# The output projection in three fp32r passes, its input and weights split in two on the chip

**Profile.** How to read it: one execution, slowest core, us unless ns; L and a number is a source line. 1 busy time by engine, 2 the same in 40 slices (tenths; PEclk the granted TensorE clock), 3 DMA queues, 4 the chain that set the end, 5 groups by cost and what they waited for, 6 DMA issues and landing times.

```text
span 510.7 us, 6386 instructions
## 1 busy us (share of the span) xinstructions
PE 463.8 (91%) x2486; PEld 412.2 (81%) x2486; DVE 254.0 (50%) x441; ACT 197.6 (39%) x410; POOL 103.9 (20%) x89
## 2 busy tenths in 40 slices
PE   4928568899999999999999999999999999999997
PEld 4807257788799799898799799898799799889996
DVE  1492674746643365746643365746643365642100
ACT  3564256435521434435521334435521334541111
POOL 3246326432000011432000011422000011540000
PEclk9967698899999999999999999999999999999999
DMA  7743321100000400100000400200000000000000
GB/s 194 180 155 116 114 62 28 44 1 0 16 1 0 104 1 1 58 1 0 16 2 1 102 1 1 58 1 0 17 0 2 15 1 0 16 1 15 2 15 16
DMA packets 16355, 17.34 MB, mean 34 GB/s; under 512 B 9727, under 2 KB 13763, under 8 KB 16325
## 3 DMA queue, kind: packets, MB, share of 16 engines
q1 hardware_dynamic: 16325, 16.93, 11.7%
HBM read 14.70 MB, written 2.23 MB: 33 GB/s over the span
## 4 chain that ended last, share of the span: by engine, by line
PE 81%; DVE 8%; ACT 6%; issue 2%; POOL 2%; DMA 1%; SPq 0%; ACTq 0%; DVEq 0%
PE spatial L833 40%; PE front L833 20%; PE hidden L833 20%; DVE early L656 3%; DMA stream<-qT 1%; POOL v_lo L274 1%; DVE early L668 1%; DVE stream L689 1%; ACT early L366 1%; ACT vn L435 1%; DVE early L667 1%; ACT h_hi L413 0%; ACT u_hi L403 0%; DVE stream L658 0%; DVE stream L693 0%
## 5 line engine op out<-in xcount | busy, mean ns | idle before, releaser
L833 PE MATMUL spatial<-w_hi,v_hi 128*128 128x362 f32 (+1 forms) x384 | 134.6, 350 | 4.1 <-POOL v_lo L274 4.0
L833 PE MATMUL spatial<-w_lo,v_hi 128*128 128x362 f32 (+1 forms) x384 | 126.3, 329 | 0.0
L833 PE MATMUL spatial<-w_hi,v_lo 128*128 128x362 f32 (+1 forms) x384 | 126.0, 328 | 0.0
L833 PEld LDWEIGHTS spatial<-w_hi,v_hi 128*128 128x128 f32 x384 | 72.8, 190 | 13.3 <-POOL v_lo L274 6.6
L833 PEld LDWEIGHTS spatial<-w_lo,v_hi 128*128 128x128 f32 x384 | 72.9, 190 | 3.0
L833 PEld LDWEIGHTS spatial<-w_hi,v_lo 128*128 128x128 f32 x384 | 72.6, 189 | 0.0
L753 DVE TENSOR_TENSOR late<-spatial,late 128x362 f32<-128x362 f32 (+1 forms) x48 | 25.2, 533 | 69.2 <-ACT late L459 60.7
L254 POOL TENSOR_TENSOR u_lo<-stream,u_hi 128x362 fp32r<-128x362 f32 (+1 forms) x12 | 11.2, 936 | 220.6 <-ACT u_hi L403 220.6
L274 POOL TENSOR_TENSOR v_lo<-vn,v_hi 128x512 fp32r<-128x512 f32 x32 | 41.1, 1285 | 60.6 <-ACT v_hi L450 60.6
L459 ACT ACTIVATE late<-hidden 128x362 f32<-128x362 f32 (+1 forms) x48 | 22.7, 474 | 68.8 <-PE hidden L833 68.7
L732 DVE BATCH_NORM_STATS2 bst<-vn 128x6 f32<-128x512 f32 x36 | 24.9, 693 | 33.0 <-ACT vn L435 33.0
(11 more groups left out here) (159 smaller groups left out, 843.8 us busy)
## 6 DMA issues: line engine op xcount, KB each, us to landing
late<-wT SPq DMA_DIRECT2D x8, 544.0 KB, 3.6
early<-kT SPq DMA_DIRECT2D x4, 544.0 KB, 4.2
stream<-qT SPq DMA_DIRECT2D x4, 544.0 KB, 4.0
v_sb<-vN SPq DMA_DIRECT2D x8, 256.0 KB, 4.8
out<-late SPq DMA_DIRECT2D x8, 181.0 KB, 1.9
ds_sb<-dft_s SPq DMA_DIRECT2D x1, 1164.5 KB
out<-late SPq DMA_DIRECT2D x4, 182.0 KB, 1.9
late<-wT SPq DMA_DIRECT2D x2, 272.0 KB, 3.9
```

Of the source, the lines that this page charges most:

```text
L833: return nc.tensor.matmul(out, lhsT, rhs, start=start, stop=stop)
```

**Old kernel.**

| | before |
|---|---|
| median of 3 runs | 512.08 us |
| the profiled execution's span | 510.7 us |
| TensorE matmuls busy | 463.8 us, 91% of the span, 2486 instructions |
| VectorE / ScalarE / GpSimd busy | 254.0 us / 197.6 us / 103.9 us |
| chain that ended last, by engine | PE 81%; DVE 8%; ACT 6%; issue 2%; POOL 2%; DMA 1% |
| matmuls of the projection | 96 records, 31.2 us busy, 468 ns mean |
| mean granted TensorE clock | 0.970 |

**Task.**

```python
# _moe2_ref, per batch: x is [1088, 128], w_in [128, 1024], w_spatial [1088, 1088], w_out [512, 128]
h = np.maximum(x @ w_in, 0.0)
u, v = (h[..., :d_ff // 2], h[..., d_ff // 2:])
v_n = (v - mean(v)) / np.sqrt(var(v) + 1e-06)
v_s = np.einsum('ts,bsd->btd', w_spatial, v_n) + b_spatial[None, :, None]
gated = u * v_s
return gated @ w_out
```

**Patch.**

`w_out` is loaded into a raw tile (placed over `v_lo`, which is not yet in use) and split once into `wo_hi` by ScalarE and `wo_lo` by GpSimd. Each gated tile is copied by ScalarE into `g_hi` (`g_round`), GpSimd writes `g_lo` (`g_rest`), and `project` uses three fp32r matmuls for each of four tiles. VectorE may overwrite a gated tile once its rest has been taken. In TensorE's order `project(s, 0)` and `project(s, 1)` stand later. Buffers get explicit addresses.

```diff
-        wo_sb = sb("wo_sb", [P, K2, DM])
+        wo_sb = [sb(f"wo_{x}", [P, K2, DM], F32R) for x in ("hi", "lo")]
+        wo_raw = sb("wo_raw", [P, K2, DM], over="v_lo")
+        g_part = [sb(f"g_{x}", [P, K2, CW], F32R) for x in ("hi", "lo")]
@@ sync
-            sp.dma_start(wo_sb[:], w_out.rearrange("(k p) d -> p k d", p=P)).then_inc(ld_const, 16)
+            sp.dma_start(wo_raw[:], w_out.rearrange("(k p) d -> p k d", p=P)).then_inc(ld_wo, 16)
@@ gpsimd
+            def g_rest(b, c, d):
+                i = (b * NC + c) * K2 + d
+                tn = CHUNKS[c][1]
+                pool.wait_ge(g_rounded, i + 1)
+                pool.tensor_tensor(g_part[1][:, d, 0:tn], gT[:, d, 0:tn], g_part[0][:, d, 0:tn].bitcast(F32),
+                                   ALU.subtract).then_inc(g_split, 1)
@@ scalar
+            def g_round(b, c, d):
+                i = (b * NC + c) * K2 + d
+                tn = CHUNKS[c][1]
+                act.wait_ge(gate_done, i + 1)
+                if d == 0 and (b or c):
+                    act.wait_ge(out_done, b * NC + c)
+                act.activation(g_part[0][:, d, 0:tn], gT[:, d, 0:tn], ACT.Copy).then_inc(g_rounded, 1)
@@ scalar, body: between q_round(b, 0) and q_round(b, 1)
-                    for d in range(K2):
-                        gate_u(s, 0, d)
+                    gate_u(s, 0, 0)
+                    gate_u(s, 0, 1)
+                    g_round(s, 0, 0)
+                    gate_u(s, 0, 2)
+                    g_round(s, 0, 1)
+                    gate_u(s, 0, 3)
+                    g_round(s, 0, 2)
+                    g_round(s, 0, 3)
@@ scalar, body: before query(b, 1, 0) of batch 0
+                        act.wait_ge(ld_wo, 16)
+                        act.activation(wo_sb[0][:], wo_raw[:], ACT.Copy).then_inc(raw_rounded, 1)
@@ vector, gate
-                if d == 0 and (b or c):
-                    dve.wait_ge(out_done, b * NC + c)
+                if b or c:
+                    dve.wait_ge(g_split, i - K2 + 1)
@@ tensor, project
+                if i == 0:
+                    pe.wait_ge(raw_split, 4)
                 for d in range(K2):
-                    pe.wait_ge(gate_done, i * K2 + d + 1)
-                    last = mm(XP[1][:, 0:tn], wo_sb[:, d, :], gT[:, d, 0:tn], d == 0, d == K2 - 1)
+                    pe.wait_ge(g_split, i * K2 + d + 1)
+                    last = three(XP[1][:, 0:tn], [w[:, d, :] for w in wo_sb], [g[:, d, 0:tn] for g in g_part],
+                                 d == 0, d == K2 - 1)
@@ tensor, body
                 if not front:
-                    mix(1, 0, 0, 1)
+                    mix(1, 0)
                     project(s, 0)
-                    mix(1, 0, 1, 9)
...
                     query(b, 1, 0)
+                    query(b, 1, 1)
+                    mix(1, 0, 2, 4)
                     if b:
                         project(s, 0)
-                    query(b, 1, 1)
-                    mix(1, 0, 2, 4)
                     numden(b, 0)
...
-                mix(2, 0, 0, 5)
+                mix(2, 0, 0, 7)
                 if do_spatial:
                     project(s, 1)
-                mix(2, 0, 5, 9)
+                mix(2, 0, 7, 9)
```

More of the change, by code:

```diff
@@ L3 @@
 from contextlib import ExitStack
+import math
 F32 = mybir.dt.float32
@@ L30 @@
 BONE = 96
+SCRATCH = 1024
+BASE = SCRATCH + 128
 def mixer_kernel(nc, qT, kT, vN, wk, wq, dft_s, cos_d, sin_d, center, w1, w2, w_in, wT, b_sp, w_out, out):
@@ L35, in mixer_kernel, with sb @@
     with ctx:
-        def sb(name, shape, dt=F32):
-            return ctx.enter_context(nc.sbuf_tensor(name, shape, dt))
+        place = {"end": BASE}
+        def sb(name, shape, dt=F32, over=None):
+            size = -(-4 * math.prod(shape[1:]) // 32) * 32
+            place[name] = place["end"] if over is None else place[over]
+            if over is None:
+                place["end"] += size
+            return nc.alloc_sbuf_tensor_at(name, shape, dt, offset=place[name])
         def sem(name):
@@ L111, in mixer_kernel @@
             raw_split u_rounded u_split h1_done h1_rounded h1_split h1_used x1_done x2_rounded x2_split v_proj v_relu
-            stats_done std_v vn_done v_rounded v_ready s_done u_proj u_relu gate_done out_done out_copied stored
+            stats_done std_v vn_done v_rounded v_ready s_done u_proj u_relu gate_done out_done out_copied stored g_rounded g_split ld_wo
             dve_chain"""
@@ L120, in mixer_kernel @@
          h1_used, x1_done, x2_rounded, x2_split, v_proj, v_relu, stats_done, std_v, vn_done, v_rounded, v_ready,
-         s_done, u_proj, u_relu, gate_done, out_done, out_copied, stored, dve_chain) = [sems[n] for n in names.split()]
+         s_done, u_proj, u_relu, gate_done, out_done, out_copied, stored, g_rounded, g_split, ld_wo,
+         dve_chain) = [sems[n] for n in names.split()]
         ld_w = [ld_w0, ld_w1]
@@ L233, in _ @@
             pool.wait_ge(setup, 8)
-            for n, (raw, parts) in enumerate(((wq_raw, wq_sb), (wi_raw, wi_sb), (w2_raw, w2_sb))):
+            for n, (raw, parts) in enumerate(((wq_raw, wq_sb), (wi_raw, wi_sb), (w2_raw, w2_sb), (wo_raw, wo_sb))):
                 pool.wait_ge(raw_rounded, n + 1)
-                pool.tensor_tensor(parts[1][:], raw, parts[0][:].bitcast(F32), ALU.subtract).then_inc(raw_split, 1)
+                pool.tensor_tensor(parts[1][:], raw[:], parts[0][:].bitcast(F32), ALU.subtract).then_inc(raw_split, 1)
             def w_rest_of(n):
@@ L293, in _ @@
             pool.wait_ge(w_rest, NT + 1)
-            for b in range(B):
+            for b in range(B + 1):
+                s = b - 1
                 if b:
-                    for c in range(NC):
[L297 to L301, removed]
+                    for n in range(NT):
+                        v_rest(s, n)
+                    for c in range(NC - 1):
+                        for d in range(K2):
+                            g_rest(s, c, d)
+                if 0 < b < B:
+                    u_rest(b, 0)
+                    g_rest(s, 2, 0)
+                    u_rest(b, 1)
+                    g_rest(s, 2, 1)
+                    u_rest(b, 2)
+                    g_rest(s, 2, 2)
+                    for c in range(NC):
+                        x2_rest(b, c)
+                    g_rest(s, 2, 3)
+                elif b:
+                    for d in range(K2):
+                        g_rest(s, 2, d)
+                if b == 0:
+                    for c in range(NC):
+                        x2_rest(b, c)
         @block.scalar
@@ L518, in body @@
                 if spatial:
+                    g_round(s, 1, 0)
                     gate_u(s, 1, 1)
@@ L523, in body @@
                 if spatial:
+                    g_round(s, 1, 1)
                     gate_u(s, 1, 2)
@@ L528, in body @@
                 if spatial:
+                    g_round(s, 1, 2)
                     gate_u(s, 1, 3)
+                    g_round(s, 1, 3)
+                    gate_u(s, 2, 0)
                     out_copy(s, 1)
-                    gate_u(s, 2, 0)
                 if front:
@@ L534, in body @@
                     square(b, 0)
+                    if spatial:
+                        g_round(s, 2, 0)
                     if b:
@@ L561, in body @@
                     if spatial and c == 0:
+                        if not front:
+                            g_round(s, 2, 0)
                         gate_u(s, 2, 1)
+                        g_round(s, 2, 1)
                     if spatial and c == 1:
                         gate_u(s, 2, 2)
+                        g_round(s, 2, 2)
                         gate_u(s, 2, 3)
@@ L572, in body @@
                     x2_round(b, 2)
+                if spatial:
+                    g_round(s, 2, 3)
                 if spatial and not front:
@@ L912, in dft_over_s @@
                     if b == 0:
-                        pe.wait_ge(ld_const, 32)
+                        pe.wait_ge(ld_const, 16)
                 else:
@@ L1245 @@
     }
-    nc = bacc.Bacc("TRN2", target_bir_lowering=False, num_devices=1)
+    nc = bacc.Bacc("TRN2", target_bir_lowering=False, num_devices=1, dynamic_dma_scratch_size=SCRATCH)
     args = [nc.dram_tensor(n, a.shape, mybir.dt.from_np(a.dtype), kind="ExternalInput").ap()
```

**Effect.** The kernel now needs 4.4% more time.

The changed kernel took 534.43 us (median of four runs: 532.00, 532.40, 536.46, 539.94), the kernel before 512.47 us on the same chip. The ratio is 1.0436, 95% interval 1.0394 to 1.0478: 4.4% slower, and above the forecast range. The four runs differ more among themselves than those of before, by 8 us, and go with the mean granted clock: 0.965, 0.968, 0.955 and 0.949.

What follows compares the result with a forecast made beforehand. TensorE was taken to bound most of the kernel. Losses of 6.9, 0.3 and 0.5 us less 3.8 us gained made 3.9 us slower, shaded to 3.2 for slack: 515.3 us, range 510.5 to 518.0.

Steps and rivals of the forecast that it cites:

- the mechanism in the query stretch: Batches 1 to 3, gating of chunk 0 to Fourier layer: delayed ScalarE copies lengthen the chain TensorE awaits, 2.3 us each, 6.9 us.
- the term for batch 0: Batch 0: loading and splitting w_out puts a wait and copy of some 0.6 us before query copies, costing 0.5 us.
- eight inner projections: The inner projections outside the three query stretches: each keeps its 0.47 us gain from fp32r matmuls, 3.8 us together.
- the end: Last projection: no gain, as its final tile first passes ScalarE and GpSimd; it ends about 0.3 us later.
- the rival: Whole kernel: ScalarE's delay mostly absorbed, projections keep about 5 us against 1 us at the ends, 508.3 us; chance faster 0.19.

**Why the prediction was wrong.**

**The main cause.** Predicted were 515.3 us, 510.5 to 518.0; measured were 534.4 us. The direction was forecast rightly, the size was not. The change puts ScalarE's new work and new waits ahead of copies on which TensorE hangs. In batch 0 ScalarE waits 4.6 us for the load of w_out before it copies a query; that wait alone, added to the kernel before, took it from 513.2 to 517.1 us (ratio 1.0081, 1.0037 to 1.0125), and in its profile 4.85 of the 5.0 us were lost before the first gated tile. In batches 1 to 3 ScalarE rounds four gated tiles before it rounds the second query chunk, and copies out a projection that now runs later before it copies the fourth query. With w_out split later and then only this order on ScalarE changed, same work on every engine, the kernel went from 529.6 to 520.7 us, and the stretch from the first gated tile of a batch to the first of its next chunk (the query stretch) from 26.5 us (28.0 with a drop of the clock) to 23.25 us; the kernel before has 23.7. In the profiled run the kernel lost 11.5 us up to the first gated tile, 10.0 us in three query stretches and 6.2 us in the rest of those three batches.

**Right: the mechanism in the query stretch; too small: its size.** The prediction said that the chain of query copies, features, reciprocals and fold is what TensorE waits for, that the four copies delay it by 1.4 us, and the later projection by about 0.9 more, 2.3 us a batch and 6.9 us in all. The stretch lost 2.8 us in two batches and 4.3 us in the third. The two delays are real and separate: moving the four copies behind two query copies took 1.8 us off, putting the projection back took 1.6 us off in the batch without a clock drop, and a kernel with both delays removed had 3.2 us less. The rounding of the second query chunk began only 1.1 us later, not 1.4 (3.22 against 2.10 us after the first gated tile), but the split behind it on VectorE was held up by GpSimd, which the prediction did not count: with GpSimd's subtractions cut to 8 columns, the stretch lost 2.3 us. The row that shows it is VectorE's query split in the changed kernel, beside GpSimd:

```profile
256.27 1.62 DVE L702 TENSOR_TENSOR h_lo<-stream,h_lo 64x362 fp32r<-64x362 f32 x2 [1.49 <-ACT h_lo L384]
```
```profile
253.16 3.80 POOL L299 TENSOR_TENSOR g_lo<-late,g_hi 128x364 fp32r<-128x364 f32 x4 [2.58 <-ACT g_hi L505]
```

The pair took 1.62 us while GpSimd was busy until 256.96, and 1.08 us with GpSimd's work cut short. The gated multiplies at 253.48 and 254.24, of the same time, took 0.54 us as always; they read one operand from PSUM, while the split reads both from SBUF. The Trainium skill's page "GPSIMD Engine Reference", section "1. Specifications", says that GpSimd shares its SBUF interfaces with VectorE and that they contend when VectorE is in a two-port mode or has two SBUF inputs. By that rule these rows are as they should be.

**Wrong: the term for batch 0.** It was put at 0.5 us, for a wait and a copy of 0.6 us together. The wait was 4.6 us: in the queue w_out stands behind 1164.5 KB of tables, and it landed 11.2 us after its issue. The prediction gave the wait no length from the queue. The query copy was late by 3.5 us, the reciprocals behind it began 3.7 us late, and the fold ended 6.8 us late (46.86 against 40.10 us). The other 3.1 us came from GpSimd and VectorE meeting in other places than before: two of the products behind the reciprocals took 1.95 and 2.49 us instead of 0.54 and 0.70, and a copy 2.31 instead of 0.16 us, beside GpSimd's splits of the spatial weights, while the sum at the end of the fold, which met one before (3.00 us), now took 0.7 us.

```profile
36.45 1.95 DVE L724 TENSOR_TENSOR stream<-stream,early 128x362 f32<-128x362 f32 x1
...
40.75 2.49 DVE L724 TENSOR_TENSOR stream<-stream,early 128x362 f32<-128x362 f32 x1
```
```profile
35.52 2.48 POOL L256 TENSOR_TENSOR w_lo<-late,w_hi 128x1088 fp32r<-128x1088 f32 x1 [9.80 <-ACT w_hi L349]
...
40.37 5.20 POOL L256 TENSOR_TENSOR w_lo<-late,w_hi 128x1088 fp32r<-128x1088 f32 x2 [2.37 <-ACT w_hi L349]
```

Between the fold and the first gated tile 4.8 us more were lost, and there the clock was lower: the granted clock from 30 to 120 us was 0.74, against 0.83 before. How much of this part belongs to the change is not settled. Four kernels that have the same batch 0, with w_out split later, ended the fold 0.3 to 1.3 us earlier than the kernel before, and still had their first gated tile 4.5, 0.5, 5.5 and 1.4 us behind it, at 0.78, 0.82, 0.79 and 0.83 granted. For the fastest run of the changed kernel (532.0 us, 19.9 us over the fastest before) an estimate leaves about 5.5 us for batch 0, when the profile's losses elsewhere are taken off (8.5 us in three query stretches without a clock drop, 6.2 us in the rests of the batches, 0.3 us gained at the end). That is near the 4 to 5 us of the wait alone.

**Wrong: that eight inner projections keep 0.47 us each.** The prediction counted 3.8 us of gain. Two of the eight, those of the last batch, gained 0.44 us each. The other six lie in the rests of batches 1 to 3, from the first gated tile of the second chunk to the next batch. Each rest was to win 0.9 us and lost 1.4, 1.5 and 3.3 us: with the last batch 5.4 us were lost where 3.8 were to be gained. The reordering on ScalarE in the query stretch did not touch this (two of them 1.4 and 1.5 us again), and without GpSimd's subtractions 0.5, 0.5 and 2.2 us remained. So about 1 us of each is the low part: TensorE waits 0.6 us for it in the second projection, which with this wait took 2.87 us instead of 2.43, and 1.23 us in the third one beside batch 3, where no keys are computed in front of the projection. What remains, 1.4 us short of the forecast gain in batches 1 and 2, was lost for the most part in the MLP. Against the kernel before, TensorE fell back there by 1.2 us, with the low parts' subtractions and without them: 0.2 us at a wait for ScalarE's squares (0.58 us instead of 0.36), 0.7 us around a new wait, and 0.3 us more before the third projection.

```profile
202.79 0.43 PE L899 MATMUL hidden<-h_hi,w_hi 128*128 128x362 f32 x1 [0.47 <-DVE h_lo L780]
```

This fits the rounding of gated tiles that stands before ScalarE's copies of the MLP, but no run moved that by itself, so the cause is not shown. The prediction worked out what one projection costs TensorE and multiplied, without asking at each place whether its operands would be there, or what the rounding of its tiles holds up.

**Roughly right: the end.** The last tile's path through ScalarE and GpSimd was to cost 0.3 us; from the last gated multiply to the end of the span it was 5.7 us instead of 5.1, 0.6 us more, with 0.76 us of waiting for `g_lo`.

**Not in the sum at all: the clock.** Behind waits in a query chain (1.8 us in one piece) TensorE was granted 1.2 GHz for a while in some of the chains, and such a chain took 1.5 us longer (28.0 against 26.5 us with the same instructions); in the changed kernel's other two batches the same wait brought no drop. The four runs of the changed kernel lie 8 us apart, with mean granted clocks from 0.949 to 0.968; only the slowest was profiled, so where the others lost less is not shown.

**A slip in the rival.** The rival's terms, 5 us kept against 1 us lost from 512.1 us, give 508.1 us, not 508.3. Nothing hangs on it.

**What to carry to other kernels.**

When work moves to an engine that is not the bottleneck, look at what stands behind it in that engine's order, and for which of these the bottleneck waits; here the same four small copies, on a ScalarE that is 40% busy, cost TensorE 1.8 us a batch ahead of the copies that it waits for, and nothing in a gap: the stretch with them there was 0.44 us shorter than in the kernel before. Ask this at every place in a batch where the work is put in, not only at the one that looks tight. If a piece of TensorE's work is moved later, move whatever waits for its result on other engines too, or everything behind that wait moves with it. For a wait for a load put into a prologue, find out when that load lands, from what stands before it in the queue.

**What the runs showed of the hardware.**

VectorE's operations with two SBUF inputs were held up by GpSimd's subtractions at the same time and ended after them: 1.62 instead of 1.08 us for a pair, 1.95 and 2.49 us instead of 0.54 and 0.70 us for single ones. In the changed kernel's trace nine such operations over 362 or 364 columns began while a subtraction of GpSimd ran, and all nine ended 0.39 us after it; two over 272 columns ended 0.30 us after it, however long the overlap. This holds also for a GpSimd operation on one single partition. Here VectorE's residual sum took 2.37 us, 0.54 us otherwise, beside a subtraction over one row of 1088 elements:

```profile
88.86 2.37 DVE L791 TENSOR_TENSOR stream<-stream,early 128x362 f32<-128x362 f32 x1
```
```profile
88.34 2.50 POOL L312 TENSOR_TENSOR w_tb<-late,w_tb 1x1088 fp32r<-1x1088 f32 x1
```

The order decides who is held. In the kernel before, VectorE's sum started first, 0.10 us ahead of the same subtraction; it took its 0.54 us, and the subtraction took 2.80 us:

```profile
80.88 0.54 DVE L725 TENSOR_TENSOR stream<-stream,early 128x362 f32<-128x362 f32 x1
```
```profile
80.98 2.80 POOL L291 TENSOR_TENSOR w_tb<-late,w_tb 1x1088 fp32r<-1x1088 f32 x1
```

The Trainium skill's page "SBUF — State Buffer", section "Terms", calls the ports that VectorE and GpSimd share a lock held for the full instruction, in which the loser blocks. That is what these rows show, for a subtraction over one partition as for those over 128.
